# ScalarE copies the fourth unit of transposes ahead of the first group's exponentials

**Profile.** One profiled execution on the slowest core, in us unless ns is written; L12 is line 12 of the kernel. 1 busy time (PEld: TensorE's weight loads), 2 busy tenths in 40 slices (PEclk: granted clock), 3 DMA queues, 4 the chain that ended last, 5 costly groups with the idle time before them and its releaser, 6 DMA issues.

```text
span 636.9 us, 11609 instructions
## 1 busy us (share of the span) xinstructions
PE 580.7 (91%) x3350; PEld 492.5 (77%) x3350; DVE 399.1 (63%) x1093; ACT 241.3 (38%) x593; POOL 258.6 (41%) x301
## 2 busy tenths in 40 slices
PE   3799999999997999999999999999999826999994
PEld 1566767667677898998999999999899714777773
DVE  3666666576674212587388388387488466489992
ACT  1657657566573112112112112112121224377661
POOL 2675665756653210122032022122032225177885
PEclk9999999999998999999999999999999967999997
DMA  5134243342420401000100100200205203988710
GB/s 154 44 107 137 80 132 110 101 139 80 128 75 1 160 0 67 35 0 35 66 1 35 66 0 0 99 0 0 100 0 224 108 34 131 343 316 331 287 45 17
DMA packets 42456, 60.33 MB, mean 95 GB/s; under 512 B 25709, under 2 KB 29933, under 8 KB 39232
## 3 DMA queue, kind: packets, MB, share of 16 engines
q1 hardware_dynamic: 40576, 57.60, 26.6%
q0 software_dynamic: 1856, 2.44, 1.3%
HBM read 50.36 MB, written 11.44 MB: 97 GB/s over the span
## 4 chain that ended last, share of the span: by engine, by line
PE 81%; issue 5%; DVE 5%; ACT 5%; DMA 3%; DVEq 1%; SPq 0%; POOL 0%; POOLq 0%; ACTq 0%
PE psS L1252 35%; PE psS L1115 9%; PE psT L1292 8%; PE psO L1145 7%; PE psT L1333 6%; PE psS L1333 6%; PE psT L1167 5%; PE psS L1292 4%; ACT prob L661 2%; DVE nmax L836 2%; ACT PT L677 1%; PE psS L1328 1%; PE psT L1322 1%; DMA qbd<-qT 1%; DMA token_list<-meta,row_idx 1%
## 5 line engine op out<-in xcount | busy, mean ns | idle before, releaser
L1252 PE MATMUL psS<-xsH,WH 128*128 128x384 f32 x432 | 146.5, 339 | 4.6 <-DVE xsL L887 3.2
L1252 PE MATMUL psS<-xsH,WL 128*128 128x384 f32 x432 | 145.2, 336 | 0.0
L1252 PE MATMUL psS<-xsL,WH 128*128 128x384 f32 x432 | 145.2, 336 | 0.0
L575 POOL TENSOR_TENSOR hL<-hmax,hH 128x384 fp32r<-128x384 f32 x36 | 43.8, 1217 | 207.6 <-ACT hH L724 207.6
L896 DVE SCALAR_TENSOR_TENSOR dot_junk<-xo,w9b 128x512 bf16<-128x512 f32 x135 | 104.9, 833 | 0.0
L1115 PE MATMUL psS<-kd,qbd 128*128 128x512 f32 (+7 forms) x320 | 92.6, 422 | 11.2 <-DMA qbd<-qT 8.8
L525 POOL TENSOR_SCALAR prob<-prob,rinv 128x576 f32<-128x576 f32 (+2 forms) x144 | 78.5, 563 | 47.7 <-DVE rinv L831 47.7
L836 DVE TENSOR_REDUCE nmax<-psS 128x1 f32<-128x576 f32 (+2 forms) x144 | 64.2, 485 | 48.2 <-PE psS L1115 46.5
L661 ACT ACTIVATE prob<-psS,nmax 128x576 f32<-128x576 f32 (+2 forms) x144 | 74.4, 533 | 44.1 <-DVE nmax L836 44.1
L1252 PEld LDWEIGHTS psS<-xsH,WH 128*128 128x128 f32 x432 | 81.6, 189 | 5.6 <-POOL WL L530 3.4
L1115 PEld LDWEIGHTS psS<-kd,qbd 128*128 128x128 f32 x320 | 54.3, 194 | 35.7 <-issue 25.4
(11 more groups left out here) (153 smaller groups left out, 844.4 us busy)
## 6 DMA issues: line engine op xcount, KB each, us to landing
raw<-wexp SPq DMA_DIRECT2D x24, 1024.0 KB, 6.1
wst<-wpack SPq DMA_DIRECT2D x16, 384.0 KB, 4.2
kraw<-kT SPq DMA_DIRECT2D x16, 288.0 KB, 3.4
qbd<-qT SPq DMA_DIRECT2D x32, 144.0 KB, 3.6
out<-xo SPq DMA_DIRECT2D x18, 256.0 KB, 2.0
x_rows<-xo SPq DMA_DIRECT2D x18, 256.0 KB, 2.2
vd<-v_main SPq DMA_DIRECT2D x16, 256.0 KB, 3.0
w9b<-w SPq DMA_DIRECT2D x1, 2304.0 KB, 8.9
```

The source lines that it names most:

```text
L1252: last = pe.matmul(psS[:, m, 0:TB], w_up(wb, m, kc, j), xb[:, kc, :], start=(kc == 0 and r == 0), stop=(kc == DC - 1 and r == 2))
```

**Timings so far.**

| | before |
|---|---|
| time, median of 3 runs | 640.29 us (639.25 to 640.82) |
| time of the profiled execution | 638.95 us |
| its span in the trace | 636.9 us |
| mean granted TensorE clock | 0.976 |
| PE busy | 580.7 us (91%) |
| PEld busy | 492.5 us (77%) |
| DVE busy | 399.1 us (63%) |
| ACT busy | 241.3 us (38%) |
| POOL busy | 258.6 us (41%) |
| PE busy in the stretch 80 to 120 us, in the attention stage | 38.08 of 40 us |
| ACT busy in the same stretch | 24.45 of 40 us |
| DVE busy in the same stretch | 26.37 of 40 us |

**Task.**

```python
def _attn_ref(q, k, v):                     # q, k, v: (4, 8, 576, 64)
    scores = scale * np.matmul(q, k.transpose(0, 1, 3, 2))
    mask = block_i >= block_j               # causal by blocks of 64
    scores = np.where(mask, scores, -1000000000.0)
    scores = scores - np.max(scores, axis=-1, keepdims=True)
    attn = np.exp(scores)
    attn = attn / (np.sum(attn, axis=-1, keepdims=True) + 1e-09)
    return np.matmul(attn, v)

def reference(**kwargs):
    x = _attn_ref(q, k, v)                  # then tokens x 512: 2304 x 512
    x = max(x @ w1, x @ w2, x @ w3) @ w_out # d_ff 768
    # tokens whose skip score is positive go to one of 8 experts
    # (512 -> 1024 -> 512, relu), times the gate, added to x
```

**Change tried.** In ScalarE's `pair`, the copy of unit 3 (the fourth unit) stands directly behind the copy of unit 1, ahead of the exponentials of group 0 of the next pair, instead of behind them. Nothing else is changed: the order on the other engines, the semaphores and the amount of work are the same.

```diff
             def pair(n, t):
                 probs_odd(n, t, 1)
+                probs_odd(n, t, 3)
                 exps(n + 1, 1 - t, 0)
-                probs_odd(n, t, 3)
                 exps(n + 1, 1 - t, 1)
                 probs_odd(n, t, 5)
                 exps(n + 1, 1 - t, 2)
```

**Effect.** The edit saved 1.0% of the run time.

| | before | after |
|---|---|---|
| time, median of 4 runs | 639.77 us (638.88 to 640.82) | 633.48 us (632.26 to 634.33) |
| ratio | 1 | 0.990, 95% interval 0.9876 to 0.9923 |
| span of the profiled execution | 636.9 us | 630.2 us |
| mean granted TensorE clock | 0.976 | 0.976 |
| PE busy | 580.7 us (91%) | 580.8 us (92%) |

The kernel became 6.3 us faster by the medians, 6.7 us by the spans. The attention stage ends 7.3 us earlier; 0.6 us of that is not there at the end.

The account below looks back on a forecast made before the run. TensorE was taken to bound the attention stage. 15 pairs at up to 0.48 us make 7.2 us, less about 0.8 us for tight places and the first pair: 640.3 - 6.4 = 633.9 us, range 632.6 to 637.5.

Parts of the forecast that it names:

- The main cause: Attention stage: the sixth unit's wait for the PSUM bank ScalarE empties, 0.48 us in the pair shown, disappears.
- ScalarE's idle time made the copy free: ScalarE, attention stage: moved ahead, the 0.65 us copy runs from about 105.1 to 105.75, in time in which ScalarE idled.
- The first term: TensorE, each pair: without the sixth unit's wait, the third group's scores move up from 107.97 to 107.49; up to 0.48 us.
- The second: VectorE's copy of the fifth unit, ending at 108.23 just ahead of the seventh unit's transposes, takes back at most about 0.1 us.
- The third: ScalarE: the first group's exponentials start at about 105.8 instead of 105.43, some 0.35 us later, leaving 0.3 us of slack.
- The first pair: First pair of heads: normalisation is late there; about 0.8 us was taken off for it and the two tight places together.
- All of it lies on the path: Whole kernel: all 6.4 us gained in attention shorten the total, because the stages behind start when this one ends.
- The way to the other side: Exponentials held up 1.5 us, beyond their 1.2 us lead, lose 0.3 us per pair: about 645 us; chance of slower 0.03.

**Why the prediction was right.**

The prediction was 633.9 us (632.6 to 637.5); 633.48 us was measured, against 639.77 us before, a ratio of 0.990 (0.9876 to 0.9923).

**The main cause** is the one that was named. In each of 15 pairs of heads, TensorE's sixth unit of transposes waited for a PSUM bank that ScalarE emptied only after the first group's exponentials. Moving that copy ahead of them removed the wait, and the attention stage became 7.3 us shorter. The evidence: the waits, 7.5 us in total, are gone from the trace of the kernel after. With the sixth unit of transposes moved behind half of the third group's scores, and ScalarE's order as before, the kernel took 632.88 us against 641.65 us on the same chip (ratio 0.9859). With the copy made one exponential later than before it took 650.77 us against 641.65 us, and the pair grew by 0.67 us with a wait that grew by 0.67 us. With both orders changed at once it took 633.41 us against 641.29 us, no more gain than with either.

**That ScalarE's idle time made the copy free** was half right. The copy cost next to nothing because it nearly fits ahead of the end of the maxima: in the changed kernel it ends at 102.57, they at 102.32. But a kernel that left this idle time empty (2.56 us per pair) and made the copy between the two exponentials kept most of the gain: a pair of heads took 11.08 us against 10.97 after and 11.47 before. What counts is when the bank is emptied, not which gap is filled.

**The size was right in the sum, partly by luck: terms were mis-sized and in part cancelled.**

| per pair | predicted | measured |
|---|---|---|
| the third group's scores start sooner | 0.48 us | 0.70 us |
| given back at VectorE's copy of the fifth unit | at most 0.1 us | 0.20 us |
| delay of the exponentials | 0.35 us | 0.09 us |
| net | about 0.43 us | 0.50 us |
| times 15 | 6.4 us | 7.5 us; the next stage starts 7.3 us sooner |

That the time came out 0.4 us from the forecast is luck as well: the stage gained 7.3 us where 6.4 were forecast, and 6.3 us of it stand in the medians.

The first term: the prediction took the wait's worth from the idle time that PE's row shows, 0.48 us. But the start of the scores counted from that of the fifth unit (1.47 us before, 106.50 to 107.97; 0.77 us after, 103.43 to 104.20) fell by 0.70 us. The idle time is counted from a modelled end that lies after the point at which the next matmul can start: seven transposes take 0.93 us together, while three and four of them, apart, took 0.49 and 0.66. The idle time of the weight loads ahead of the sixth unit, 0.72 us in the kernel before, would have given this term.

The second: the prediction placed the seventh unit 0.48 us sooner, with the scores. The scores came 0.70 us sooner, and so the unit ran into the copy that VectorE still made at its old time. With VectorE's copy moved ahead of two short operations a pair took 10.77 us and the kernel 629.37 us against 641.29 us (ratio 0.9808; that of the change is 0.990, and about half of this difference is not explained by the pair's length). The 0.20 us is thus shown to be a wait, not TensorE's own time.

The third: the prediction let the copy start 1.20 us after the third and fourth units' transposes and the exponentials follow behind its end, at 1.90 us. The copy started at 1.08 us, ScalarE's next instruction began before the one ahead of it had ended (102.45 against 102.57), and the exponentials stood at 1.62 us.

**The first pair** was said to gain less, because normalisation is late there. It gained 0.49 us, as much as most others (from the start of its transposes to that of its values 8.76 us before, 8.27 after). That step was wrong, and small.

**"All of it lies on the path"** was nearly right: 7.3 us at the stage's end became 6.7 us of span. The dense stage took 296.1 us before and 296.3 after (first to last of its matmuls), and what follows 143.5 and 143.9 us. Over the profiled executions of this study that last part lay between 143.5 and 145.3 us with the same code, so the 0.6 us is not put down to the change.

**The way to the other side**, exponentials so late that the third group's scores wait for them, exists. With ScalarE held up by another 0.60 us in the changed kernel, the scores waited about 0.2 us per pair, and the kernel still beat the one before: 636.39 against 641.65 us, a pair of 11.23 against 11.47 us. The prediction put the break-even where the exponentials come 1.2 us later than before the change. In the held-up kernel they ended 0.70 us later, and 0.24 us were left to the old pair. By an estimate from these two numbers, taken one to one, the break-even lies near 0.9 us.

**What to carry to other kernels.**

When two engines share the emptying of a small ring of PSUM banks, ask of each copy which matmul waits for its bank, and place it by that time, not by which of the engine's waits is longest: here moving a 0.65 us copy 1.8 us ahead gained 1%, and moving it one exponential back cost 1.5%. Size such a removal by the idle time of the weight loads in front of the unit that waits (0.72 us here) or by distances between starts of TensorE's rows, not by the idle time that the matmuls' row shows: 0.70 us was the wait worth, 0.48 it showed. Then follow the moved-up work to the next engine that still runs at its old time: the first wait that was left, 0.28 us at VectorE's copy, went by swapping two lines there, worth 0.20 us per pair.

**What the runs showed of the hardware.**

- A recorded end of a matmul overstates when the next can start. In the trace before, the fifth unit's transposes end at 106.99 by the row (106.50 and 0.49), while in the trace after the sixth unit's follow within 0.93 us for all seven. The Trainium skill, TensorE: Matmul & The Clock Gate, section Single matmul latency, describes a matmul's latency as a constant part for issue and drain beside the streaming of its columns. By its section Step-by-step: what each phase is for, the drain of one matmul overlaps the filling for the next; the rows here agree in kind.
- A group of scores that is held up by a semaphore costs more than its wait: its four matmuls took 1.13 us where they waited for the exponentials (also where the wait shown was only 0.19 us) and 1.03 us where they didn't. The held-up group's weights were not loaded behind the matmuls ahead of it: their row starts with that of the matmuls (both at 105.80), where it otherwise starts 0.11 us ahead (104.09 and 104.20).
- Two consecutive ScalarE instructions out of PSUM with lengths of 0.49 and 0.33 us took 0.60 us from the start of the first to the start of what followed them (103.15 to 103.75), not 0.82. The Trainium skill, ScalarE: Activation LUTs, section What ACT_TABLE_LOAD costs, gives an overlap of about 93 ns between ACTIVATEs that follow each other; the rows agree (two overlaps in 0.22 us).
- The granted clock differs between executions at the same place. While TensorE passes from attention to the dense stage with a wait of about 3 us for the low part of the dense stage's input (xsL), it was granted a mean of 0.75 and 0.82 in the stretches 188 to 192 and 192 to 196 us of the kernel after, some of that time at the lower level of 1.2 GHz; in the kernel with the copy between the exponentials it stayed at 1.00, the level of 2.4 GHz, through its handover, and its dense stage took 294.8 us against 296.3. In the kernel with VectorE's copy moved it was 0.70 in the stretch 20 to 24 us, after a wait of 2 us for the first normalised tiles, where the kernel after had 1.00; its first values started at 30.29 us instead of 28.86, so that its profiled span (629.7 us) shows little of its gain. A span from one execution can thus be off by more than 1 us, and pair lengths tell more. The repeated runs of the kernel with both orders show the same: a span of 635.5 us at a mean clock of 0.970 and of 629.7 us at 0.978.
